# Gathering the first batch's spectra from SBUF instead of through DRAM

## The edit

In batch 0 the 16 groups of the first transform are evacuated into one SBUF tile, first_spec (96 x 8192), and are not stored. Each z_in load of batch 0 is a transfer from 4 partitions of first_spec to the 128 partitions of z_in; the first waits for the 16 evacuations. The loads of x for groups 8 to 19 and the first part of fwd are issued ahead of the gathers without stores between them. To make room, first_spec shares its bytes with three den buffers, o_sb, yt_hi, yt_lo and zp_in, which are used later, and four places instead of eight take the evacuated groups of batches 1 to 3.

```diff
--- before.py
+++ after.py
@@ -162,14 +162,9 @@
     return r + 3 if late(r) else r + 2
 
 
-def s1_place(g):
-
-    return g % 8 if g < S1N + 4 else g % 4
-
-
 def s1_stores(i, g):
 
-    return sum(1 for u in range(g) if s1_place(u) == i)
+    return sum(1 for u in range(S1N, g) if u % 4 == i)
 
 
 SET_STARTS = [t for t in range(NT) if t == 0 or set_of(t) != set_of(t - 1)]
@@ -246,12 +241,21 @@
         xt = several("xt", 2, P, 2, KH, 192, dt=F16)
         neg = sb("neg", P, D)
         ythr, s4_out = several("ythr", 2, P, D), several("s4_out", 2, P, D)
-        zp_in = several("zp_in", 2, ROWS, TP, D)
-        yt_hi, yt_lo = several("yt_hi", 2, P, KH, 480, dt=F16), several("yt_lo", 2, P, KH, 480, dt=F16)
-        num, sq, den = (several(n, 4, P, GB * BANK) for n in ("num", "sq", "den"))
+        num, sq = (several(n, 4, P, GB * BANK) for n in ("num", "sq"))
         g_hi, g_lo = several("g_hi", 3, P, GB, TOK, dt=F32R), several("g_lo", 2, P, GB, TOK, dt=F32R)
-        s1_out += [den[i][0:ROWS, a:a + 2 * D] for i in (1, 2) for a in (0, 2 * D)]
-        o_sb = several("o_sb", 2, P, KH, TOK)
+        early = sb("early", P, 3 * GB * BANK + 2 * KH * TOK + 4 * KH * 240 + 2 * TP * D)
+        first_spec = early[0:ROWS, 0:NP * D]
+
+        def part(first, i, width, pieces):
+            return early[:, first + i * width:first + (i + 1) * width].rearrange("p (a b) -> p a b", a=pieces)
+
+        den = several("den", 1, P, GB * BANK) + [early[:, i * GB * BANK:(i + 1) * GB * BANK] for i in range(3)]
+        at = 3 * GB * BANK
+        o_sb = [part(at, i, KH * TOK, KH) for i in range(2)]
+        at += 2 * KH * TOK
+        yt_hi, yt_lo = ([part(at, i, KH * 240, KH).bitcast(F16) for i in pair] for pair in ((0, 1), (2, 3)))
+        at += 4 * KH * 240
+        zp_in = [part(at, i, TP * D, TP)[0:ROWS] for i in range(2)]
 
         h_ps = [ps(f"h_ps{i}", P, GB, BANK) for i in range(2)]
         o_ps = ps("o_ps", P, KH, BANK)
@@ -265,7 +269,7 @@
         s_z = [sem(f"s_z{i}") for i in range(4)]
         s_inv = [sem(f"s_inv{i}") for i in range(4)]
         s_zp = [sem(f"s_zp{i}") for i in range(2)]
-        s_st1 = [sem(f"s_st1{i}") for i in range(8)]
+        s_st1 = [sem(f"s_st1{i}") for i in range(4)]
         s_st4 = [sem(f"s_st4{i}") for i in range(2)]
         s_sto = [sem(f"s_sto{i}") for i in range(2)]
         x_dve, x_act, x_tot, k_x = (sem(n) for n in ("x_dve", "x_act", "x_tot", "k_x"))
@@ -335,11 +339,17 @@
 
             def load_z(c):
                 n, k2 = divmod(c, K2)
-                if c % K2 < 4:
-                    for i in range(8):
+                if c == 0:
+                    sp.wait_ge(e1, S1N)
+                if n and c % K2 < 4:
+                    for i in range(4):
                         sp.wait_ge(s_st1[i], 16 * s1_stores(i, (n + 1) * S1N))
                 if c >= 4:
                     sp.wait_ge(p2, c - 3)
+                if n == 0:
+                    load(z_in[c % 4][:, :],
+                         first_spec[k2 * 4:(k2 + 1) * 4, :], s_z[c % 4])
+                    return
                 load(z_in[c % 4][:, :], spec1[n, k2 * 4:(k2 + 1) * 4, :].rearrange("r (p d) -> (r p) d", d=D), s_z[c % 4])
 
             def load_inv(c):
@@ -363,7 +373,7 @@
             def store_s1(g):
                 sp.wait_ge(e1, g + 1)
                 n, u = divmod(g, S1N)
-                load(spec1[n, :, u * 2 * D:(u + 1) * 2 * D], s1_out[s1_place(g)], s_st1[s1_place(g)])
+                load(spec1[n, :, u * 2 * D:(u + 1) * 2 * D], s1_out[g % 4], s_st1[g % 4])
 
             def store_s4(c):
                 sp.wait_ge(e4, c + 1)
@@ -402,15 +412,14 @@
             load(mix_stage(0), w_r.rearrange("(h p) e -> p h e", p=P), s_wc)
             load(mix_stage(1), w_i.rearrange("(h p) e -> p h e", p=P), s_wc)
             load(bias_sb[:, :], bias, s_wc)
-            for g in range(S1N):
-                store_s1(g)
-                if g % 2 == 1 and g // 2 + 4 < S1N // 2 + 2:
-                    load_x(g // 2 + 4)
-            load_fwd(0)
+            for k in range(4, S1N // 2 + 2):
+                load_x(k)
+                if k == S1N // 2:
+                    load_fwd(0)
+                    load_inv(0)
+                    load_inv(1)
             for c in range(4):
                 load_z(c)
-            load_inv(0)
-            load_inv(1)
             load_x(S1N // 2 + 2)
             load_inv(2)
             load_inv(3)
@@ -723,9 +732,12 @@
 
             def evacuate_s1(g, bank):
                 act.wait_ge(p1, g + 1)
-                if s1_stores(s1_place(g), g):
-                    act.wait_ge(s_st1[s1_place(g)], 16 * s1_stores(s1_place(g), g))
-                act.activation(s1_out[s1_place(g)], bank[0:ROWS], ACT.Copy).then_inc(e1, 1)
+                if g < S1N:
+                    act.activation(first_spec[:, g * 2 * D:(g + 1) * 2 * D], bank[0:ROWS], ACT.Copy).then_inc(e1, 1)
+                    return
+                if s1_stores(g % 4, g):
+                    act.wait_ge(s_st1[g % 4], 16 * s1_stores(g % 4, g))
+                act.activation(s1_out[g % 4], bank[0:ROWS], ACT.Copy).then_inc(e1, 1)
 
             def evacuate_s2(c, bank):
                 act.wait_ge(p2, c + 1)
@@ -986,7 +998,7 @@
                 dve.tensor_scalar(xt[c % 2][:, :, :, 0:64], xt[c % 2][:, :, :, 128:192], -1.0, None, ALU.mult).then_inc(e2n, 1)
 
             def evacuate_s1(g, bank):
-                i = s1_place(g)
+                i = g % 4
                 dve.wait_ge(p1, g + 1)
                 dve.wait_ge(s_st1[i], 16 * s1_stores(i, g))
                 dve.tensor_scalar(s1_out[i], bank[0:ROWS], 1.0, None, ALU.mult).then_inc(e1, 1)
```

## What the kernel has to compute

```python
def _attn_ref(x, w_r, w_i, b_r, b_i):            # x: (4, 3008, 256)
    X = np.fft.rfft(x, axis=1)
    Xr, Xi = X.real.astype(np.float32), X.imag.astype(np.float32)
    Yr = Xr @ w_r - Xi @ w_i + b_r
    Yi = Xr @ w_i + Xi @ w_r + b_i
    Yr = np.sign(Yr) * np.maximum(np.abs(Yr) - 0.01, 0.0)
    Yi = np.sign(Yi) * np.maximum(np.abs(Yi) - 0.01, 0.0)
    return np.fft.irfft(Yr + 1j * Yi, n=x.shape[1], axis=1)

def _moe_ref(x, w_in, w_out, a, b):              # x: (12032, 256), w_in: (256, 2048)
    h = x @ w_in
    P = a[0] + a[1] * h + a[2] * h**2 + a[3] * h**3
    Q = 1.0 + np.abs(b[0]) * np.abs(h) + np.abs(b[1]) * h**2
    return (P / (Q + 1e-06)) @ w_out
```

## The kernel as it stood

| | |
|---|---|
| median of 3 runs | 1408.68 us (1407.75 to 1409.11) |
| the profiled execution | 1407.91 us, span 1406.0 us, granted TensorE clock 0.997 |
| PE busy | 1366.8 us (97%) |
| DVE busy | 1308.3 us (93%) |
| ACT busy | 1209.7 us (86%) |
| POOL busy | 632.6 us (45%) |
| DMA | 97850 packets, 188.07 MB, mean 134 GB/s |

### One profiled run, no edit

One profiled execution on the slowest core, in us unless ns is written; L12 is line 12 of the kernel. 1 busy time (PEld: TensorE's weight loads), 2 busy tenths in 40 slices (PEclk: granted clock), 3 DMA queues, 4 the chain that ended last, 5 costly groups with the idle time before them and its releaser, 6 DMA issues.

```text
span 1406.0 us, 21581 instructions
## 1 busy us (share of the span) xinstructions
PE 1366.8 (97%) x7406; PEld 963.7 (69%) x7406; DVE 1308.3 (93%) x1630; ACT 1209.7 (86%) x1750; POOL 632.6 (45%) x417
## 2 busy tenths in 40 slices
PE   7988999999999999999999999999999999999997
PEld 3865677677777776777777776776766666666666
DVE  5676999999999989999999999999999999999998
ACT  4687998988988989888888988888888889898985
POOL 0001544444444444444445545545545555555554
PEclk9999999999999999999999999999999999999999
DMA  8986666666457656656555656555555545555453
GB/s 275 283 245 141 150 159 140 139 145 152 105 125 160 151 111 142 131 119 132 118 125 116 129 111 131 124 115 110 117 113 111 117 90 118 116 111 115 86 100 72
DMA packets 97850, 188.07 MB, mean 134 GB/s; under 512 B 11152, under 2 KB 57680, under 8 KB 97744
## 3 DMA queue, kind: packets, MB, share of 16 engines
q0 software_dynamic: 29952, 98.58, 38.3%
q1 hardware_dynamic: 67792, 88.12, 21.3%
HBM read 50.60 MB, written 37.49 MB: 63 GB/s over the span
## 4 chain that ended last, share of the span: by engine, by line
PE 75%; DVE 12%; DMA 4%; issue 3%; POOL 2%; ACT 2%; SPq 0%; ACTq 0%; POOLq 0%
PE h_ps L569 28%; PE o_ps L599 10%; PE o_ps L584 10%; PE o_ps L586 10%; PE d L484 6%; DVE den L1118 3%; PE d L546 3%; DVE num L1124 3%; DVE g_hi L1113 3%; PE d L502 2%; POOL g_lo L1203 2%; DVE num L1138 2%; DMA spec<-s_out 2%; PE d L477 2%; PE d L471 2%
## 5 line engine op out<-in xcount | busy, mean ns | idle before, releaser
L1203 POOL TENSOR_TENSOR g_lo<-num,sq 128x940 fp32r<-128x940 f32 (+1 forms) x205 | 474.3, 2314 | 65.5 <-DVE num L1124 64.1
L1195 POOL DMA_DIRECT2D den<-sq x208 | 182.5, 877 | 695.6 <-ACT sq L820 467.2
L584 PE MATMUL o_ps<-g_hi,wout_hi 128*128 128x470 f32 (+1 forms) x832 | 341.3, 411 | 2.1 <-DVE g_hi L1113 2.1
L586 PE MATMUL o_ps<-g_hi,wout_lo 128*128 128x470 f32 (+1 forms) x832 | 309.7, 373 | 0.0
L569 PE MATMUL h_ps<-yt_hi,win_hi 128*128 128x470 f16 (+1 forms) x832 | 300.7, 361 | 4.0 <-DVE num L1141 4.0
L569 PE MATMUL h_ps<-yt_lo,win_hi 128*128 128x470 f16 (+1 forms) x832 | 298.7, 359 | 0.0
L569 PE MATMUL h_ps<-yt_hi,win_lo 128*128 128x470 f16 (+1 forms) x832 | 298.7, 359 | 0.0
L1138 DVE TENSOR_TENSOR num<-h_ps,num 128x940 f32<-128x940 f32 (+1 forms) x208 | 232.4, 1117 | 32.8 <-ACT num L823 31.2
L1141 DVE SCALAR_TENSOR_TENSOR num<-num,coef,h_ps 128x940 f32<-128x940 f32 (+1 forms) x208 | 245.2, 1179 | 7.4
L1118 DVE SCALAR_TENSOR_TENSOR den<-den,g_hi 128x940 f32<-128x940 f32 (+1 forms) x208 | 250.6, 1205 | 0.2
L1113 DVE SCALAR_TENSOR_TENSOR g_hi<-num,sq 128x940 fp32r<-128x940 f32 (+1 forms) x208 | 231.7, 1114 | 0.1
(11 more groups left out here) (153 smaller groups left out, 1528.9 us busy)
## 6 DMA issues: line engine op xcount, KB each, us to landing
den<-sq POOLq DMA_DIRECT2D x200, 470.0 KB, 4.4
z_in<-spec SPq DMA_DIRECT2D x96, 128.0 KB, 3.1
spec<-s_out SPq DMA_DIRECT2D x96, 128.0 KB, 2.9
xw<-in_x SPq DMA_DIRECT2D x31, 384.0 KB, 5.1
out_t<-o_sb SPq DMA_DIRECT2D x25, 470.0 KB, 5.1
spec<-s1w SPq DMA_DIRECT2D x56, 192.0 KB, 3.3
zp_in<-spec SPq DMA_DIRECT2D x22, 480.0 KB, 5.1
inv_in<-in_inv SPq DMA_DIRECT2D x96, 64.0 KB, 2.3
```

The costliest lines, as they stand in the source:

```text
L584: pe.matmul(o_ps[:, h, 0:w], wout_hi[:, f, h * P:(h + 1) * P], g_hi[q % 3][:, j, 0:w], start=f == 0, stop=False)
L586: mm = pe.matmul(o_ps[:, h, 0:w], wout_lo[:, f, h * P:(h + 1) * P], g_hi[q % 3][:, j, 0:w], start=False, stop=False)
L1203: pool.tensor_tensor(g_lo[r % 2][:, :, 0:cols(r)], ring(num, r), ring(sq, r), ALU.mult).then_inc(n_g, 1)
```

## On the chip

The kernel now needs 6.0% more time.

The changed kernel takes 1493.54 us (median of 4 runs, 1491.8 to 1495.76) against 1408.66 us: the ratio is 1.0604, with a 95% interval of 1.059 to 1.0617. The profiled execution has a span of 1489.9 us, against 1406.0 us.

A forecast was written before the change was run, and what follows sets the result against it. Front bound by latency up to the first spectrum, by the DMA engines from about 58 us: 35 to 57 us more for gathers, less 4 us saved, made 31 to 53 us longer; +39 us taken, 1448 us, range 1410 to 1495.

The forecast's parts named there:

- the store hop: Before the first spectrum: one store after the first transform's last evacuation, 3.06 us, which the change removes.
- Where the loss stays: Front, before the feed-forward slots: 31 to 53 us longer; the rest, bound by TensorE, keeps that.
- The saving: Up to the first spectrum: the 3.06 us store and 15 stores ahead of it removed, 4 us with earlier loads of x.
- Four engines instead of 16: Batch 0's 24 gathers: shared out by four source rows, carried by four engines, 47 us against 12, 35 us more.
- the price of one gather: Each batch 0 gather: 2.0 us at 61 ns a packet, or 2.9 us at 11.4 GB/s an engine.
- The strongest case against: Front: gathers spread over all sixteen engines, cost what loads cost, store hop saved: 1404.5 us; chance of faster 0.17.

## Review

### Why the direction was right and the size too small

**The cause.** The change makes the kernel 84.9 us slower because each gather reads four SBUF partitions that lie side by side. These gave 25 GB/s together, 5.2 us for 128 KB, where a copy of the same size from 128 partitions ran at some 330 GB/s. With the four rows 24 partitions apart and nothing else changed in the gather, the kernel took 1417.07 us, 76.5 us less. The parts of the loss:

| | us | step |
|---|---|---|
| new layout, data through DRAM as before | 1407.25 | |
| transfers inside SBUF from 128 partitions | 1404.61 | -2.6: the store hop saved |
| copies of 124 rows instead of 128 | 1416.73 | +12.1: four engines instead of 16 |
| four rows 24 partitions apart | 1417.07 | +0.3: nothing clear of noise |
| four rows side by side (the changed kernel) | 1493.54 | +76.5: the four partitions' own rate |

**Where the loss stays: right.** The prediction said that the front (the part before the feed-forward slots) is bound by latency up to the first spectrum and by the DMA engines from about 58 us on, and that the rest, bound by TensorE, keeps what the front loses. The slots began at 121.9 us before and at 205.8 us after, and the rest took 1284.1 us in both: the shift of the front is nearly the whole loss (83.9 us in the profiled executions), and nothing of it was given back.

**The saving: about right where the transfers were fast.** The prediction counted 4 us for the store hop and the earlier loads of x. With each gather replaced by a copy of 128 rows the kernel took 1404.61 us, 3.7 us less than the kernel before and 2.6 us less than the new layout through DRAM. In the changed kernel almost none of it arrived. The gathers were issued at 22.9 us, when the last evacuation ended, and the first load before at 27.1 us; but TensorE began the first spectrum at 29.9 us, and before at 30.2 us.

**Four engines instead of 16: right, but overpriced.** The prediction argued that a source of four rows is shared out over four engines. With rows 24 partitions apart 27.1% of the 16 engines were busy while only gathers moved, the share of 4.3 engines, and with copies of 124 rows, which 16 does not divide, 26.0%. Copies of 124 rows cost 12.1 us more than copies of 128 rows. The Trainium skill has that rule in "DMA: Bandwidth & Descriptors", section "Why a DMA increments its semaphore by 16 and not by 1": a transfer uses the largest number of engines, up to 16, that divides both sides' slowest dimension, which is four for 4 and 128 rows and for 124. The runs agree. The forecast took 35 us more on these four engines to be 31 us more of kernel. With the rows apart, at 45 ns a packet, the same sum gives 23 us more on the four engines and 19 us more of kernel, and the kernel took about 9 us more than before (1417.07 against 1408.3 us). So a longer time of four engines was not a longer front one for one; where the slack lay was not looked into.

**The step that failed: the price of one gather.** The prediction gave it 2.0 us (32 packets at the 61 ns of the mixed traffic) to 2.9 us (the 11.4 GB/s per engine of the kernel's accumulating transfers inside SBUF), so four engines were to move 46 to 66 GB/s. They moved 25 GB/s: a packet took 137 ns, a gather 4.4 us of each of its engines (32 packets) and 5.2 us in all, gaps included. With 137 ns in place of 61 the prediction's own sum gives 24 x 4.4 = 105 us where it was 12, less 4 us saved, +89 us, and +84.9 us was measured. That this comes so near is partly chance, as the same sum overshot with the rows apart. Both of its prices came from rows in which every transfer touches 96 or 128 partitions; they say what an engine can move and nothing of what four partitions can give. With the same packets on four engines, but the rows 24 partitions apart, the rate was 82 to 123 GB/s and the kernel took 1417.1 us. So the packets were not the limit; the neighbourhood was. "SBUF — State Buffer", the section on the DMA port swizzle, in the Trainium skill gives partitions 0 to 3 one port and 27.6 GB/s, by which a gather takes about 4.7 us (an estimate). The traces agree, with 25 GB/s for reading. The prediction named this figure, left it out of its sum and gave it no chance of its own.

**The range.** The measured 1493.54 us lie inside the stated range of 1410 to 1495 us, just below its top. The two prices of the sum reach only 1440 to 1462 us, and no step of the sum leads to the top of the range. That it held the measured time is luck and no support for the sum.

**What the slow gathers did to the rest.** From 30 to 100 us the kernel moved 7.66 MB where it had moved 18.87 MB, and the other transfers landed later (the stores of the fourth transform after 7.2 us instead of 4.4) while the engines were busy for 44.8% instead of 90.2%. These stores are half of the chain of waits from 24 to 125 us, and SyncE's issuing a third; single issues took up to 3.9 us where most had taken 0.3 to 0.5 us. We read this as transfers queueing on the four engines that the gathers hold, on which all others have a share too; no view shows single engines, and it is not shown. Moving the gathers to GpSimd's queue gave back 43.2 us and to ScalarE's 32.7 us, so part of the loss is how they stand in one queue with the rest. With only the first 12 of the 24 spectra gathered the loss was 39.0 us. It is a price per gather and not a collision in one place.

**The strongest case against, at 1404.5 us.** It said what would happen if all 16 engines carried the gathers at the price of the loads. With each gather replaced by a copy of 128 rows the kernel took 1404.61 us. Its condition did not hold for the gathers. That the time agrees to 0.1 us is partly chance: the single runs lay between 1402.4 and 1406.4 us.

### What to carry to other kernels

Before a trip through DRAM is replaced by a transfer inside SBUF, ask which partitions each single transfer reads: few and neighbouring ones cap it at a rate (25 GB/s for four here) that no row of well-spread transfers will show. Compare that with the hop that is saved, which was worth 2.6 us here, and remember that slow pieces on a few engines can hold up the other transfers (here these landed about 3 us later each). If such a gather is needed, give the rows of one gather a distance of many partitions (here by reordering a matrix's columns, which added no instruction and won 76.5 us; 24 partitions is the only distance that was tried, and no run shows that another does as well), and keep the outer dimension divisible by 16: 124 rows in place of 128 cost 12.1 us.

### What the runs showed of the hardware that was not expected

- Copying 124 rows took the kernel 12.1 us longer than copying 128 (1416.73 against 1404.61 us), though less is copied. While hardly anything but such copies moved, 26.0% of the 16 engines were busy, the share of 4.2.
- Four partitions side by side gave 25 GB/s, and four that lie 24 apart 82 to 123 GB/s, with about the same share of the DMA engines busy (two to three tenths): 137 ns and 45 ns for a packet of 1 KB.
- The limit does not depend on which of two queues is used: by GpSimd's software queue the same gathers ran at 6.3 GB/s an engine, a quarter of 25 GB/s.
- A DMA view can be far from full, 44.8% here, while transfers bound the kernel: the busy share is a mean over 16 engines and does not show that a few of them may be the limit.
